# Attention in front of two MLPs: loads in another order, products of zeros at the start, transposes and values a unit further behind, the first activation amid the last units

## The chip, the cores and the metric

The kernel runs on one core of a Trainium2 chip. The metric is the device time of one execution in microseconds (us). Before the change the median of three runs is 593.6 us.

## What is computed

Attention over a window of 16 positions plus 24 block summaries, then an MLP with an ELU, then a mixture of eight experts of which each token takes one.

```python
def _attn_ref(q, k, v):                      # (2, 8, 768, 64)
    k_sum = k.reshape(B, H, nb, 32, D).max(axis=3)
    v_sum = v.reshape(B, H, nb, 32, D).mean(axis=3)
    scores_l = scale * np.matmul(q, k.transpose(0, 1, 3, 2))      # kept where |i - j| < 16
    scores_s = scale * np.einsum('bhsd,bhnd->bhsn', q, k_sum) + np.log(32)
    a = softmax(concatenate([scores_l, scores_s]))
    return np.matmul(a, np.concatenate([v, v_sum], axis=2))
def _moe_ref(x, w_in, w_out):                # x (1536, 512), w_in (512, 2048)
    h = x @ w_in
    g = np.where(h > 0.0, h, np.exp(np.minimum(h, 0.0)) - 1.0)
    return g @ w_out
# _moe2_ref: per token the expert of the largest logit, relu(x @ w1[e]) @ w2[e], scaled by two gates
```

## The kernel before

Attention runs as 24 units, six to each of four phases (batch times half of the heads). In a unit TensorE makes the scores, VectorE their maxima, ScalarE the exponentials, VectorE the norm; TensorE then transposes the probabilities (two units behind the scores), ScalarE copies them, and TensorE multiplies them by the values (three units behind). Once a phase TensorE also makes the block means of the values, ScalarE places them beside the first unit's values, and a DMA shares them with the other units of the phase. The queue of SyncE issues loads and these sharings in program order, and a sharing waits for its means, so the loads behind it wait too. Amid the units ScalarE and VectorE split the first weight chunks of the MLP into a high and a low part, and behind unit 23 TensorE begins the MLP's first products (`up`). The MLP's 48 steps and the experts follow.

Of the kernel before, what the change touches and what calls it, by code (L numbers as in the profile page):

```python
# [7 lines left out]
ALU = mybir.AluOpType  # L8
ACT = mybir.ActivationFunctionType
# [22 lines left out]
def build_kernel(nc, q, k, v, consts_in, consts_bf, w_in, w_out, gates, w_gate, w1, w2, out):  # L32
# [74 lines left out]
    with ctx:  # L107
# [3 lines left out]
        def sem(name):  # L111
            return ctx.enter_context(nc.semaphore(name))
# [73 lines left out]
        def region(start, end):  # L186
# [84 lines left out]
            gates_in xs_split x_low0 x_ready l1_done h_neg h_exp g_full g_high g_ready l2_done row_act  # L271
            row_dve x2t_psum x2t_sb lg_done rt rt_exp rt_e pick_ready rank_psum placed x2_out scattered
            tb guess_step guess_ready again_hi again_lo table_ready idx_in gi_first gi_ready oi_ready wsplit_hi wsplit_lo xs_psum xs_high
            xs_ready eh_done relu_act relu_dve et_psum hs_high hs_ready y_sb slot_done scale_ready cum_init""".split()
        (consts, cst_in, bf_in, k_copied, kq_ready, q_zero, ksum_done, ksum_ready, vm_done, vm_sb,
         s_psum, max_raw, n_max, p_exp, p_eps, p_inv, p_norm, pt_psum, pt_sb, av_done, o_sb, zero_sent, zero_in, w_high, w_low_early, w_low,
         gates_in, xs_split, x_low0, x_ready, l1_done, h_neg, h_exp, g_full, g_high, g_ready, l2_done, row_act,
         row_dve, x2t_psum, x2t_sb, lg_done, rt, rt_exp, rt_e, pick_ready, rank_psum, placed, x2_out, scattered,
         tb, guess_step, guess_ready, again_hi, again_lo, table_ready, idx_in, gi_first, gi_ready, oi_ready, wsplit_hi, wsplit_lo,
         xs_psum, xs_high, xs_ready, eh_done, relu_act, relu_dve, et_psum, hs_high, hs_ready, y_sb, slot_done,  # L280
         scale_ready, cum_init) = (sem(n) for n in names)
        k_in = [[sem(f"k_in{b}{p}") for p in range(PAIRS)] for b in range(B)]
        q_in = [[sem(f"q_in{h}{i}") for i in range(QPIECE)] for h in range(PHASES)]
        vm_shared = [sem(f"vm_shared{h}") for h in range(PHASES)]
# [10 lines left out]
        IN_AT = {11: 0, 12: 1, 19: 2}  # L295
        XSPLIT_AT = {15: 0, 16: 1, 17: 2, 18: 3}
        OUT0_AT = 20
        KSUM_AT = {3: (0, 2), 4: (0, 3), 9: (1, 0), 10: (1, 1), 14: (1, 2), 15: (1, 3)}
        MEANS_AT = {2: 0, 7: 1, 13: 2, 19: 3}
        VM_DIRECT = (1, 1, 1, 1)  # L300
        POOL_BEHIND = 4
        FIRST_UP = {UNITS - 1: 0, UNITS + 1: 1}
        XSPLIT_F = {8: 0, 9: 1, 10: 2, 11: 3}

# [8 lines left out]
        def _(sp):  # L313
# [3 lines left out]
            def load_q(h, piece):  # L317
                sp.dma_start(qd[:, h, piece, :, :], q[h, piece, :, :, :]).then_inc(q_in[h][piece], 16)
# [6 lines left out]
            def share_means(h):  # L325
                done, n = sum(VM_DIRECT[:h + 1]), VM_DIRECT[h]
                sp.wait_ge(vm_sb, done)
                if h >= 2:
                    sp.wait_ge(av_done, (h - 1) * UPP)
                first = h % 2 * UPP  # L330
                src = vW[KEYS:COLS, first:first + 1, :, :].rearrange("p a j c -> p a (j c)")
                dst = vW[KEYS:COLS, first + n:first + UPP, :, :].rearrange("p a j c -> p a (j c)")
                sp.dma_start(dst, src.broadcast_to([NB, UPP - n, DM])).then_inc(vm_shared[h], 16)
# [19 lines left out]
            load_k(0, 2)  # L353
            load_k(0, 3)
            load_q(1, 0)
            share_means(0)
            for u in range(UPP, 2 * UPP):
                load_v(u)
            load_q(1, 1)
            load_k(1, 0)  # L360
            load_k(1, 1)
            load_q(2, 0)
            share_means(1)
            for u in range(2 * UPP, 3 * UPP):
# [3 lines left out]
            load_q(2, 1)  # L368
            for c in range(2):
                load_w(c)  # L370
            share_means(2)
            load_q(3, 0)
            for u in range(3 * UPP, UNITS):
                load_v(u)
            load_q(3, 1)
# [197 lines left out]
        def _(pe):  # L573
# [92 lines left out]
                                 c == 0 and x is x_hi and w is win_hi, c == DC - 1 and w is win_lo)  # L666
                ins.then_inc(l1_done, 1)

            for i in range(UNITS + 3):
                if i < UNITS:  # L670
                    scores(i)
                if i in MEANS_AT:
                    means(MEANS_AT[i])
                if 0 <= i - 2 < UNITS:
                    turn_p(i - 2)
                if 0 <= i - 3 < UNITS:
                    values(i - 3)
                if i in FIRST_UP:
                    up(FIRST_UP[i])

# [35 lines left out]
            def down(F):  # L716
                g, f = divmod(F, FC)
                if g == 0:
                    pe.wait_ge(w_low, CHUNK_OF["out", f] - EARLY_IN + 1)
                pe.wait_ge(g_ready, F + 1)  # L720
                for j in range(GT):
                    if f == 0 and g > 0:
                        pe.wait_ge((row_act, row_dve)[j % 2], 2 * (g - 1) + j // 2 + 1 + START)
                    for a, w in ((g_hi, wout_hi), (g_hi, wout_lo), (g_lo, wout_hi)):
                        ins = mm(ACC[j][:, :], a[:, F % 2, j * P:(j + 1) * P], w[:, f, :],
                                 f == 0 and a is g_hi and w is wout_hi, f == FC - 1 and a is g_lo)
                ins.then_inc(l2_done, 1)
# [99 lines left out]
        def _(act):  # L827
# [46 lines left out]
            def split_x(g, c):  # L874
                high(x_hi[:, g, c, :], xT[:, g, 1, c, :], xs_split)

            for i in range(UNITS + 2):
                if 0 <= i - 2 < UNITS:
                    copy_p(i - 2)
                if MEANS_AT.get(i) == 0:  # L880
                    place_means(0)
                if i < UNITS:
                    exps(i)
                if MEANS_AT.get(i, 0) > 0:
                    place_means(MEANS_AT[i])
                if i in IN_AT:
                    split_chunk(IN_AT[i])
                if i in XSPLIT_AT:
                    act.wait_ge(o_sb, GROUP_DONE[0])
                    split_x(0, XSPLIT_AT[i])  # L890
                if i == OUT0_AT:
                    split_chunk(EARLY_IN)
# [30 lines left out]

            for F in range(NG * FC):
                g, f = divmod(F, FC)
                act.wait_ge(l1_done, F + 1)
                if F >= 2:
                    act.wait_ge(g_ready, F - 1)
                act.activation(hexp[:, F % 2, :], HB[F % 2][:, :], ACT.Relu, scale=-1.0).then_inc(h_neg, 1)  # L929
                act.wait_ge(h_neg, F + 1)  # L930
                act.activation(hexp[:, F % 2, :], hexp[:, F % 2, :], ACT.Exp, scale=-1.0).then_inc(h_exp, 1)  # L931
                if g == 0 and ("out", f + 1) in CHUNK_OF:
                    split_chunk(CHUNK_OF["out", f + 1])
                act.wait_ge(g_full, F + 1)
                if F >= 2:
                    act.wait_ge(l2_done, F - 1)
                high(g_hi[:, F % 2, :], hexp[:, F % 2, :], g_high)
                if g == 0 and ("in", f + EARLY_IN) in CHUNK_OF:
                    split_chunk(CHUNK_OF["in", f + EARLY_IN])
                if g + 1 < NG and f in XSPLIT_F:  # L940
                    split_x(g + 1, XSPLIT_F[f])
                if g > 0 and f == 0:
                    copy_rows(g - 1)
                if g > 0 and f in ROUTE_ACT:
                    ROUTE_ACT[f](g, 1)
# [56 lines left out]
        def _(dve):  # L1002
# [5 lines left out]
            for count, steps in ((rt, RT), (rt_exp, 2), (tb, 3)):  # L1008
                dve.sem_inc(count, steps)
            dve.memset(cum_bf[:, :, :], 0.0).then_inc(cum_init, 1)  # L1010
            dve.memset(ones8[:, :], 1.0)
            dve.memset(psum_r[:, :, :, :], 1e-9)
            for o in range(2):
# [63 lines left out]
            for r in range(RK):  # L1077
                for j in range(TILES):
                    ins = dve.tensor_copy(kW[:, r, j * HP:(j + 1) * HP, KEYS:COLS], ksum[:, 0, :, :])
                ins.then_inc(ksum_ready, 1)  # L1080
            for i in range(UNITS + 3):
                if 0 <= i - 1 < UNITS:
                    add_eps(i - 1)
                if i < UNITS:
                    maxima(i)
                if 0 <= i - 1 < UNITS:
                    invert(i - 1)
                if i < UNITS:
                    scale_max(i)
                if 0 <= i - 4 < UNITS:  # L1090
                    keep_x(i - 4)
                if 0 <= i - 1 < UNITS:
                    norm(i - 1)
                if i in KSUM_AT:
                    sum_keys(*KSUM_AT[i])
                if i == OUT0_AT + 1:
                    split_chunk(EARLY_IN)
# [102 lines left out]

            for F in range(NG * FC):
                g, f = divmod(F, FC)
                dve.wait_ge(h_exp, F + 1)
                dve.scalar_tensor_tensor(out=hexp[:, F % 2, :], in0=hexp[:, F % 2, :], scalar=-1.0,  # L1204
                                         in1=HB[F % 2][:, :], op0=ALU.add, op1=ALU.max).then_inc(g_full, 1)
                if g == 0 and ("out", f + 1) in CHUNK_OF:
                    split_chunk(CHUNK_OF["out", f + 1])
                dve.wait_ge(g_high, F + 1)
                if F >= 2:
                    dve.wait_ge(l2_done, F - 1)  # L1210
                low(g_lo[:, F % 2, :], hexp[:, F % 2, :], g_hi[:, F % 2, :], g_ready)
                if F == 0:
                    keep_x(UNITS - 1)
                if g == 0 and ("in", f + EARLY_IN) in CHUNK_OF:
                    split_chunk(CHUNK_OF["in", f + EARLY_IN])
                if g + 1 < NG and f in XSPLIT_F:
                    split_x(g + 1, XSPLIT_F[f])
                if g > 0 and f == 0:
                    copy_rows(g - 1)
                if g > 0 and f in ROUTE_DVE:  # L1220
                    ROUTE_DVE[f](g)
                if g == NG - 1 and f == 11:
                    guess_first()
# [186 lines left out]
```

## Time and profile before

| what | value |
|---|---|
| median of three runs | 593.6 us (593.09 to 593.93) |
| the profiled execution's own time | 594.02 us |
| its span in the trace | 592.2 us |
| TensorE (PE) busy, whole span | 539.6 us, 91% |
| VectorE (DVE) busy | 258.6 us, 44% |
| ScalarE (ACT) busy | 258.8 us, 44% |
| from 57.00 to 82.77 us (second half of attention) | PE 23.47, ACT 23.06, DVE 20.73 of 25.77 us |
| from 82.77 to 91.58 us (first `up` to first `down`) | PE 8.81 of 8.81 us |

The span is the time between the first and the last instruction of the one profiled execution; its own time includes what lies around it. Busy time is what an engine spent in instructions; matmuls are pipelined, so a row's duration can overlap the next row. A bracket at the end of a row gives the engine's idle time before it and what ended it.

### The profile page before, as it was taken

Reading aid. Unit: us, or ns where it says so; the run is one execution under the profiler, and the core shown is the slowest. Engines: PE = TensorE matmul, PEld = TensorE weight load, DVE = VectorE, ACT = ScalarE, POOL = GpSimd, SP = SyncE. Lnnn points to the kernel's source line nnn. Section 1 sums busy time; section 2 is a strip of 40 time slices with the busy share of each in tenths; the row PEclk is TensorE's granted clock in tenths of the full one; section 3 lists DMA queues with packets and bytes.
Section 4 is the critical chain, followed back from the end, with each engine's and each line's share of the span. In section 5 each row is a group of like instructions: output and inputs, shape, how many; then the busy total and the mean of one; then the engine's idle time right before and its main releaser. Section 6 shows DMA issues by size and latency. Waiting matters only on the chain.

```text
span 592.2 us, 10442 instructions
## 1 busy us (share of the span) xinstructions
PE 539.6 (91%) x3285; PEld 446.5 (75%) x3286; DVE 258.6 (44%) x559; ACT 258.8 (44%) x561; POOL 97.0 (16%) x193
## 2 busy tenths in 40 slices
PE   3898989999999999999999996069999999999994
PEld 3777878888888888888888885057888887888883
DVE  4675865545432234323124326648122238852211
ACT  1776875556443324334333335046222247752211
POOL 3447690000000000200000200310121111122001
PEclk9998999999999999999999999568999999999998
DMA  8553633333100002100000420399311119810100
GB/s 266 170 157 119 184 93 110 90 90 107 37 0 1 0 2 50 23 0 1 0 1 1 121 94 1 74 322 394 103 53 37 49 46 329 291 36 23 35 18 23
DMA packets 23685, 52.54 MB, mean 89 GB/s; under 512 B 3551, under 2 KB 3759, under 8 KB 23648
## 3 DMA queue, kind: packets, MB, share of 16 engines
q1 hardware_dynamic: 20576, 44.91, 23.8%
q0 software_dynamic: 3072, 7.15, 3.8%
q8 instruction: 22, 0.36, 0.3%
q14 instruction: 15, 0.12, 0.1%
HBM read 44.71 MB, written 7.14 MB: 88 GB/s over the span
## 4 chain that ended last, share of the span: by engine, by line
PE 80%; DVE 5%; ACT 5%; DMA 4%; issue 3%; SPq 1%; POOL 0%; POOLq 0%; DVEq 0%; ACTq 0%
PE bank L575 75%; ACT bank L844 2%; PE bank L766 2%; DMA stage<-in_w_in 1%; DMA estage<-in_w 1%; PE bank L747 1%; DMA qd<-in_q 1%; ACT wexp L837 1%; PE bank L690 1%; PE bank L608 1%; DVE maxr L1032 1%; DVE wexp L1019 1%; DMA xg<-x_rows,gidx 1%; ACT vW L855 1%; DVE probn L1051 0%
## 5 line engine op out<-in xcount | busy, mean ns | idle before, releaser
L575 PE MATMUL bank<-x_hl,win_hi 128*128 128x512 f32 x384 | 118.4, 390 | 0.0
L1204 DVE SCALAR_TENSOR_TENSOR hexp<-hexp,bank 128x512 f32<-128x512 f32 x48 | 33.0, 687 | 142.7 <-ACT hexp L931 142.7
L575 PEld LDWEIGHTS bank<-x_hl,win_hi 128*128 128x128 f32 x384 | 71.9, 188 | 14.9
L929 ACT ACTIVATE hexp<-bank 128x512 f32<-128x512 f32 x48 | 28.7, 597 | 123.4 <-PE bank L575 123.4
L575 PE MATMUL bank<-wexp,xs_hi 128*128 (+1 forms) x240 | 78.8, 410 | 3.3 <-DVE xs_lo L1019 1.4
L575 PE MATMUL bank<-wout_hi,g_hi 128*128 128x512 f32 x192 | 76.1, 396 | 0.7 <-DVE g_lo L1019 0.7
L575 PE MATMUL bank<-wout_hi,g_lo 128*128 128x512 f32 x192 | 74.8, 390 | 0.0
L575 PE MATMUL bank<-wout_lo,g_hi 128*128 128x512 f32 x192 | 74.8, 390 | 0.0
L575 PE MATMUL bank<-x_hl,win_lo 128*128 128x512 f32 x192 | 74.8, 389 | 0.0
L575 PE MATMUL bank<-wexp,hs_hi 128*128 x240 | 58.5, 396 | 1.7 <-ACT hs_hi L837 1.7
L575 PEld LDWEIGHTS bank<-wexp,xs_hi 128*128 128x128 f32 x240 | 46.7, 196 | 15.8 <-issue 3.0
L534 POOL DMA_INDIRECT token_of_place<-tok_id,place x12 | 12.1, 1005 | 277.0 <-DVE place L1168 274.3
L575 PEld LDWEIGHTS bank<-wexp,hs_hi 128*128 128x128 f32 x240 | 44.0, 188 | 10.8 <-issue 2.1
L1019 DVE TENSOR_TENSOR hs_lo<-bank,hs_hi 128x512 fp32r<-128x512 f32 x30 | 19.3, 685 | 71.4 <-ACT hs_hi L837 71.1
L1019 DVE TENSOR_TENSOR wexp<-estage,wexp 128x1024 f32 (+1 forms) x40 | 46.6, 1219 | 6.8 <-ACT wexp L837 6.5
L575 PE MATMUL bank<-wexp,xs_lo 128*128 (+1 forms) x120 | 48.7, 405 | 0.0
L997 ACT ACTIVATE ysb<-bank,xg 128x512 f32<-128x512 f32 x15 | 10.3, 689 | 77.7 <-PE bank L575 77.7
L1019 DVE TENSOR_TENSOR g_lo<-hexp,g_hi 128x512 fp32r<-128x512 f32 x48 | 33.2, 692 | 24.5 <-PE bank L575 14.7
L837 ACT ACTIVATE g_hi<-hexp 128x512 fp32r<-128x512 f32 x48 | 30.4, 632 | 28.7 <-DVE hexp L1204 28.7
L575 PEld LDWEIGHTS bank<-wout_hi,g_hi 128*128 128x128 f32 x192 | 36.1, 188 | 8.2 <-DVE g_lo L1019 1.2
L575 PEld LDWEIGHTS bank<-wout_hi,g_lo 128*128 128x128 f32 x192 | 36.0, 188 | 7.7
L575 PEld LDWEIGHTS bank<-x_hl,win_lo 128*128 128x128 f32 x192 | 36.0, 188 | 7.6
(153 smaller groups left out, 782.3 us busy)
## 6 DMA issues: line engine op xcount, KB each, us to landing
estage<-in_w SPq DMA_DIRECT2D x40, 512.0 KB, 6.2
vW<-in_v SPq DMA_DIRECT2D x24, 192.0 KB, 4.8
stage<-in_w_in SPq DMA_DIRECT2D x16, 256.0 KB, 2.8
stage<-in_w_out SPq DMA_DIRECT2D x16, 256.0 KB, 2.6
kT<-in_k SPq DMA_DIRECT2D x8, 400.0 KB, 6.1
x_rows<-xrow SPq DMA_DIRECT2D x3, 1026.0 KB
qd<-in_q SPq DMA_DIRECT2D x8, 384.0 KB, 6.8
vW<-vW SPq DMA_DIRECT2D x4, 240.0 KB
```

The costliest lines, as they stand in the source:

```text
L534: pool.indirect_dma_start(idxd, IndexOn(ap=place[:, j:j + 1], axis=0), tok_id[:, j:j + 1], None, bounds_check=last_place, oob_is_err=False ...
L575: return pe.matmul(o, l, r, start=start, stop=stop, skip_group_check=True)
L608: ins = pe.transpose(PT[i % 2][0:COLS, s * P:(s + 1) * P], probn[:, i % 2, s, :], ident[:, :])
L690: ins = pe.transpose(banks[j % len(banks)][:, c * P:(c + 1) * P], xrow[:, j, c * P:(c + 1) * P], ident[:, :])
L747: ins = pe.transpose(EX[:, c * P:(c + 1) * P], xg[:, u, c * P:(c + 1) * P], ident[:, :])
L766: ins = pe.transpose(ET[f // 4][:, f % 4 * P:(f % 4 + 1) * P], hs[:, f * P:(f + 1) * P], ident[:, :])
L837: act.activation(dst, src, ACT.Copy).then_inc(signal, 1)
L844: ins = act.activation(o, o, ACT.Exp, bias=nmax[:, r, s:s + 1], scale=SCALE, accum_out=psum_r[:, r, s, 0:1])
L929: act.activation(hexp[:, F % 2, :], HB[F % 2][:, :], ACT.Relu, scale=-1.0).then_inc(h_neg, 1)
L997: act.activation(ysb[:, u, :], EY[u % 2][:, :], ACT.Copy, scale=xg[:, u, DM:DM + 1])\
L1019: dve.tensor_tensor(dst, src, high.bitcast(F32), ALU.subtract).then_inc(signal, 1)
L1204: dve.scalar_tensor_tensor(out=hexp[:, F % 2, :], in0=hexp[:, F % 2, :], scalar=-1.0, in1=HB[F % 2][:, :], op0=ALU.add, op1=ALU.max).then_ ...
```

## The change

Products of zeros: VectorE sets 120 columns of the probabilities' buffer to zero, and TensorE multiplies them by themselves ten times before the first unit. The transposes stand three units behind the scores (two before), the values four (three before). Block means of phases 1 to 3 come one unit later, the key maxima a unit or two earlier. Two loads of values of phase 1 are issued ahead of the first sharing, one load of queries behind two of keys, and one ahead of the third sharing. The exponential and the activation of MLP step 0 stand amid the last units, and the split of the second output weight chunk stands behind the rounding of step 0.

```diff
-        KSUM_AT = {3: (0, 2), 4: (0, 3), 9: (1, 0), 10: (1, 1), 14: (1, 2), 15: (1, 3)}
-        MEANS_AT = {2: 0, 7: 1, 13: 2, 19: 3}
+        KSUM_AT = {2: (0, 2), 3: (0, 3), 7: (1, 0), 8: (1, 1), 13: (1, 2), 14: (1, 3)}
+        MEANS_AT = {2: 0, 8: 1, 14: 2, 20: 3}
+        WARM = 10
+        TURN_BEHIND, AV_BEHIND = 3, 4
+        FIRST_CHAIN = UNITS + 1
...
             load_q(1, 0)
+            load_v(UPP)
+            load_v(UPP + 1)
             share_means(0)
-            for u in range(UPP, 2 * UPP):
+            for u in range(UPP + 2, 2 * UPP):
                 load_v(u)
-            load_q(1, 1)
             load_k(1, 0)
             load_k(1, 1)
+            load_q(1, 1)
...
+            load_q(3, 0)
             share_means(2)
-            load_q(3, 0)
...
+            def warm():
+                pe.wait_ge(warm_zero, 1)
+                for n in range(WARM):
+                    mm(VM[0:COLS, 0:COLS], probn[:, 0, 0, :], probn[:, 0, 0, :], True, True)
+            warm()
-            for i in range(UNITS + 3):
+            for i in range(UNITS + AV_BEHIND):
...
-                if 0 <= i - 2 < UNITS:
-                    turn_p(i - 2)
-                if 0 <= i - 3 < UNITS:
-                    values(i - 3)
+                if 0 <= i - TURN_BEHIND < UNITS:
+                    turn_p(i - TURN_BEHIND)
+                if 0 <= i - AV_BEHIND < UNITS:
+                    values(i - AV_BEHIND)
...
+                if F == 0:
+                    pe.wait_ge(p_norm, UNITS)
+                    pe.wait_ge(pt_sb, UNITS)
+                    pe.wait_ge(o_sb, UNITS - 1)
...
-            for i in range(UNITS + 2):
-                if 0 <= i - 2 < UNITS:
-                    copy_p(i - 2)
+            for i in range(UNITS + TURN_BEHIND):
+                if 0 <= i - TURN_BEHIND < UNITS:
+                    copy_p(i - TURN_BEHIND)
+                if i == FIRST_CHAIN:
+                    negative_exp(0)
...
                 high(g_hi[:, F % 2, :], hexp[:, F % 2, :], g_high)
+                if F == 0:
+                    split_chunk(CHUNK_OF["out", 1])
...
+            dve.memset(probn[:, 0, 0, :], 0.0).then_inc(warm_zero, 1)
...
-                if 0 <= i - 4 < UNITS:
-                    keep_x(i - 4)
+                if 0 <= i - AV_BEHIND - 1 < UNITS:
+                    keep_x(i - AV_BEHIND - 1)
+                if i == FIRST_CHAIN + 1:
+                    activate(0)
```

`negative_exp` and `activate` are the two halves of the ELU, moved into functions: ScalarE's relu and exponential, and VectorE's add and maximum.

## Rows read from the trace of the kernel before

**Rows 1.** Timeline of TensorE: start, duration, shape; scores of units 0 and 4.

```profile
9.62 1.90 PE L575 MATMUL bank<-kW,qb 128*128 128x120 f32 x8
...
20.45 1.05 PE L575 MATMUL bank<-kW,qb 128*128 128x120 f32 x8
```

**Rows 2.** Timeline of ScalarE: exponentials of units 3, 4; a copy; a weight chunk.

```profile
22.11 0.34 ACT L844 ACTIVATE bank<-bank,nmax 128x120 f32<-128x120 f32 x1 [0.51 <-DVE nmax L1036]
...
24.59 0.34 ACT L844 ACTIVATE bank<-bank,nmax 128x120 f32<-128x120 f32 x1 [0.51 <-DVE nmax L1036]
...
33.76 0.60 ACT L863 ACTIVATE probT<-bank 120x512 f32<-120x512 f32 x1 [2.35 <-PE bank L608]
...
51.33 0.63 ACT L837 ACTIVATE win_hi<-stage 128x512 fp32r<-128x512 f32 x1 [4.85 <-DMA stage<-in_w_in]
```

**Rows 3.** Timeline of SyncE's queue: the second sharing, the first weight chunks.

```profile
36.88 0.83 SPq L333 DMA_DIRECT2D vW<-vW  x1
...
42.90 1.61 SPq L342 DMA_DIRECT2D stage<-in_w_in  x2
```

More of the change, by code:

```diff
@@ L273, in build_kernel @@
             tb guess_step guess_ready again_hi again_lo table_ready idx_in gi_first gi_ready oi_ready wsplit_hi wsplit_lo xs_psum xs_high
-            xs_ready eh_done relu_act relu_dve et_psum hs_high hs_ready y_sb slot_done scale_ready cum_init""".split()
+            xs_ready eh_done relu_act relu_dve et_psum hs_high hs_ready y_sb slot_done scale_ready cum_init warm_zero""".split()
         (consts, cst_in, bf_in, k_copied, kq_ready, q_zero, ksum_done, ksum_ready, vm_done, vm_sb,
@@ L280, in build_kernel @@
          xs_psum, xs_high, xs_ready, eh_done, relu_act, relu_dve, et_psum, hs_high, hs_ready, y_sb, slot_done,
-         scale_ready, cum_init) = (sem(n) for n in names)
+         scale_ready, cum_init, warm_zero) = (sem(n) for n in names)
         k_in = [[sem(f"k_in{b}{p}") for p in range(PAIRS)] for b in range(B)]
@@ L875, in split_x, with negative_exp @@
                 high(x_hi[:, g, c, :], xT[:, g, 1, c, :], xs_split)
-            for i in range(UNITS + 2):
-                if 0 <= i - 2 < UNITS:
-                    copy_p(i - 2)
+            def negative_exp(F):
+                act.wait_ge(l1_done, F + 1)
+                if F >= 2:
+                    act.wait_ge(g_ready, F - 1)
+                act.activation(hexp[:, F % 2, :], HB[F % 2][:, :], ACT.Relu, scale=-1.0).then_inc(h_neg, 1)
+                act.wait_ge(h_neg, F + 1)
+                act.activation(hexp[:, F % 2, :], hexp[:, F % 2, :], ACT.Exp, scale=-1.0).then_inc(h_exp, 1)
+            for i in range(UNITS + TURN_BEHIND):
[3 more added lines that the diff above has]
+                    negative_exp(0)
                 if MEANS_AT.get(i) == 0:
@@ L925, in _ @@
                 g, f = divmod(F, FC)
[L926 to L932, printed above, removed]
+                if F > 0:
+                    negative_exp(F)
+                if g == 0 and F > 0 and ("out", f + 1) in CHUNK_OF:
                     split_chunk(CHUNK_OF["out", f + 1])
@@ L1080, in _, with activate @@
                 ins.then_inc(ksum_ready, 1)
-            for i in range(UNITS + 3):
+            def activate(F):
+                dve.wait_ge(h_exp, F + 1)
+                dve.scalar_tensor_tensor(out=hexp[:, F % 2, :], in0=hexp[:, F % 2, :], scalar=-1.0,
+                                         in1=HB[F % 2][:, :], op0=ALU.add, op1=ALU.max).then_inc(g_full, 1)
+            for i in range(UNITS + AV_BEHIND):
                 if 0 <= i - 1 < UNITS:
@@ L1202, in _ @@
                 g, f = divmod(F, FC)
[L1203 to L1207, printed above, removed]
+                if F > 0:
+                    activate(F)
+                    if g == 0 and ("out", f + 1) in CHUNK_OF:
+                        split_chunk(CHUNK_OF["out", f + 1])
                 dve.wait_ge(g_high, F + 1)
@@ L1213, in _ @@
                     keep_x(UNITS - 1)
+                    split_chunk(CHUNK_OF["out", 1])
                 if g == 0 and ("in", f + EARLY_IN) in CHUNK_OF:
```

## The prediction

> The change acts in the attention stage, the first 91 us; behind it TensorE is dense, so a gain there should reach the end whole. What bounds that stage is mostly not TensorE but the loop between ScalarE's exponentials and VectorE's maxima: two exponentials of units start 2.48 us apart, with 0.51 us of waiting for the scaled maxima [rows 2]. Neither order of work in that loop changes.
>
> The products of zeros should raise the clock for the first scores, whose eight products take 1.90 us cold and 1.05 us later [rows 1]. But they end several microseconds before the queries arrive, so I count only about half of three units: 1.2 us. One more unit between norm and transpose removes ScalarE's 2.35 us wait for the transpose behind the block means [rows 2], and shorter ones elsewhere.
>
> Most of that is given back. ScalarE then waits 4.85 us for the first weight chunk [rows 2], which lands 14.5 us after the second sharing of means is issued at 36.88 us [rows 2, 3]. That sharing now comes one unit later in the order, costing 2.48 us of what was won ahead of it. Estimate: the sharing is issued 1.5 us earlier, the chunk lands 1.5 us earlier, and ScalarE just waits longer for it. In the second half the looser order saves another 1.5 us of waits. At the end of the stage the first activation is early, but its rounding still stands behind the last copy of probabilities, so TensorE waits about 0.7 us. Sum: -1.5 - 1.5 + 0.7 = -2.3 us, 591.3 us.
>
> The strongest way to slower: during the longer wait for the weight chunk TensorE idles, its clock falls, and two units run at the cold price, with the third and fourth sharings and their loads a unit later as well; then the stage ends 2.5 us later, at 596.1 us.
>
> I predict 591.3 us, with a range of 587.8 to 594.8 us; chances: faster by over 0.2% 0.63, within 0.2% 0.20, slower by over 0.2% 0.17.

## The result, and the profile after

The kernel became a little slower.

| what | before | after |
|---|---|---|
| median (20 runs each) | 593.98 us (591.14 to 597.03) | 596.18 us (593.87 to 599.10) |
| ratio, with its 95% interval | | 1.0034 [1.0018, 1.0051] |
| the profiled execution's own time / its span | 594.02 / 592.2 us | 595.0 / 593.2 us |
| TensorE / VectorE / ScalarE busy | 539.6 / 258.6 / 258.8 us | 539.3 / 260.1 / 258.1 us |
| first `up` to first `down` of the MLP | 82.77 to 91.58 us | 81.45 to 92.39 us |

From the first `down` to the end of the span both traces take the same: 592.2 - 91.58 = 500.6 us and 593.2 - 92.39 = 500.8 us. So the difference between these two traces, 0.81 us, lies in the attention stage. In the traces of the eight kernels of this document that later part takes 498.8 to 501.6 us, so it can't be excluded that it holds some of the rest. The medians differ by 2.2 us, and single executions of one kernel scatter by 5 to 6 us, so the traces are read for where time moved, the medians for how much.

The stage is cut into three stretches by four moments that every kernel has: the first exponential (of unit 0), the first exponential of unit 12, the first exponential of unit 23, and the first `down`. Before (view: busy time by stretches; columns: stretch and its length, then for PE, PEld, DVE, ACT, POOL busy time and instructions, granted clock of TensorE, busy share of the DMA engines, GB/s):

```profile
12.45:52.34 39.89, 33.63 (x608) 29.06 (x608) 24.81 (x73) 26.38 (x116) 20.91 (x69) 1.00 0.59 187
52.34:83.28 30.94, 28.64 (x408) 24.07 (x408) 23.75 (x68) 27.76 (x115) 23.55 (x58) 0.94 0.42 123
83.28:91.58 8.30, 8.30 (x79) 6.42 (x78) 4.90 (x11) 5.82 (x16) 4.68 (x10) 1.00 0.16 50
```

After, the same view:

```profile
12.12:49.15 37.03, 28.79 (x494) 25.36 (x493) 24.38 (x72) 25.45 (x115) 20.52 (x68) 0.96 0.64 206
49.15:82.95 33.80, 29.78 (x505) 26.09 (x506) 25.13 (x68) 27.46 (x115) 26.96 (x66) 0.94 0.30 80
82.95:92.39 9.44, 8.48 (x96) 6.75 (x94) 4.90 (x13) 6.02 (x17) 1.29 (x3) 1.00 0.37 120
```

The first stretch is 2.86 us shorter, the second 2.86 us longer, the third 1.14 us longer. With the first exponential 0.33 us earlier the sum is -0.33 - 2.86 + 2.86 + 1.14 = +0.81 us. The number behind POOL's is the granted clock of TensorE: it is 0.94 in the second stretch of both kernels, so the clock does not set them apart there.

The first stretch. The scores of units 0, 1 and 2 (timeline of TensorE, after) answer to [rows 1]; the clock rises amid unit 1 now:

```profile
9.28 1.90 PE L580 MATMUL bank<-kW,qb 128*128 128x120 f32 x8
...
11.38 1.39 PE L580 MATMUL bank<-kW,qb 128*128 128x120 f32 x8
...
12.81 1.05 PE L580 MATMUL bank<-kW,qb 128*128 128x120 f32 x8
```

ScalarE's rows (timeline, after) answer to [rows 2], and a fourth row is new:

```profile
19.85 0.34 ACT L859 ACTIVATE bank<-bank,nmax 128x120 f32<-128x120 f32 x1 [0.51 <-DVE nmax L1060]
...
32.11 0.60 ACT L878 ACTIVATE probT<-bank 120x512 f32<-120x512 f32 x1 [0.49 <-PE bank L613]
...
48.14 0.63 ACT L852 ACTIVATE win_hi<-stage 128x512 fp32r<-128x512 f32 x1 [5.83 <-DMA stage<-in_w_in]
...
55.03 0.60 ACT L878 ACTIVATE probT<-bank 120x512 f32<-120x512 f32 x1 [1.93 <-PE bank L613]
```

The wait for the copy behind the second means shrank from 2.35 to 0.49 us. But the wait for the first weight chunk grew from 4.85 to 5.83 us: ScalarE reaches the split of unit 11 earlier than the chunk can follow, since the chunk stands behind the second sharing in the queue. The queue's rows (timeline of SyncE, after) answer to [rows 3]: the sharing moved by 1.52 us only.

```profile
35.36 0.84 SPq L336 DMA_DIRECT2D vW<-vW  x1
...
41.40 1.64 SPq L345 DMA_DIRECT2D stage<-in_w_in  x2
```

The second stretch begins with TensorE, which had run dry behind that wait (timeline of TensorE, after):

```profile
43.37 0.60 PE L613 MATMUL bank<-cst,probn 128*120 128x128 f32 x4
49.51 1.12 PE L580 MATMUL bank<-probT,vW 120*64 120x64 f32 x16 [5.54 <-ACT probT L878]
50.56 0.58 PE L580 MATMUL bank<-cst_bf 67*128 67x480 bf16 x1
50.94 1.90 PE L580 MATMUL bank<-kW,qb 128*128 128x120 f32 x8
52.77 1.64 PE L580 MATMUL bank<-vW,cst 96*24 96x64 f32 x96
54.34 0.65 PE L613 MATMUL bank<-cst,probn 128*120 128x128 f32 x4
```

It restarts at half its clock (1.90 us for the scores), makes the means of phase 2, now due in just this unit, and only then the transpose for which ScalarE waits 1.93 us. From the first exponential of unit 12 to that of unit 15 the changed kernel takes 58.64 - 49.15 = 9.49 us, the kernel before 60.40 - 52.34 = 8.06 us: 1.43 us lost. A second loss follows at VectorE, in the scaling of four maxima for each partition (its timeline, after):

```profile
60.90 1.09 DVE L1060 TENSOR_SCALAR nmax<-maxr 128x4 f32<-128x4 f32 x1
...
64.30 1.09 DVE L1060 TENSOR_SCALAR nmax<-maxr 128x4 f32<-128x4 f32 x1
...
67.70 0.17 DVE L1060 TENSOR_SCALAR nmax<-maxr 128x4 f32<-128x4 f32 x1
70.17 1.17 DVE L1060 TENSOR_SCALAR nmax<-maxr 128x4 f32<-128x4 f32 x1
```

Alone this takes 0.17 us. The three long ones end 0.02 to 0.03 us behind a subtraction of GpSimd, 60.70 to 61.96, 64.11 to 65.37 and 70.04 to 71.32 (its timeline, after):

```profile
60.70 1.26 POOL L493 TENSOR_TENSOR x_hl<-xT,x_hl 128x512 fp32r<-128x512 f32 x1 [1.00 <-ACT x_hl L852]
...
64.11 1.26 POOL L493 TENSOR_TENSOR x_hl<-xT,x_hl 128x512 fp32r<-128x512 f32 x1 [0.46 <-ACT x_hl L852]
...
70.04 1.28 POOL L493 TENSOR_TENSOR x_hl<-xT,x_hl 128x512 fp32r<-128x512 f32 x1
```

Before, GpSimd was held up for 5.98 us ahead of 63.41 and its subtractions were further on when the maxima came: three scalings were clearly delayed there too, but took 0.74 to 0.79 us (timeline of VectorE, before):

```profile
67.72 0.74 DVE L1036 TENSOR_SCALAR nmax<-maxr 128x4 f32<-128x4 f32 x1
...
70.76 0.79 DVE L1036 TENSOR_SCALAR nmax<-maxr 128x4 f32<-128x4 f32 x1
...
73.86 0.79 DVE L1036 TENSOR_SCALAR nmax<-maxr 128x4 f32<-128x4 f32 x1
```

From unit 15 to unit 19 the changed kernel takes 71.38 - 58.64 = 12.74 us, the kernel before 71.59 - 60.40 = 11.19 us: 1.55 us lost, and the scalings of those units took 3.52 us against 1.87 us. From unit 19 to unit 23 both take about the same (11.57 and 11.69 us).

The third stretch: before, TensorE had no idle time between the first `up` and the first `down`. After, one unit's transposes and values more stand there, 1.14 us of work, and the last ones have waits of 0.96 us in all (timeline of TensorE, after):

```profile
89.53 0.60 PE L613 MATMUL bank<-cst,probn 128*120 128x128 f32 x4
90.06 0.69 PE L580 MATMUL bank<-probT,vW 120*64 120x64 f32 x16
91.01 0.69 PE L580 MATMUL bank<-probT,vW 120*64 120x64 f32 x16 [0.27 <-ACT probT L878]
92.39 0.47 PE L580 MATMUL bank<-wout_hi,g_hi 128*128 128x512 f32 x1 [0.69 <-issue]
```

Together they make the way from the first `up` to the first `down` 10.94 us instead of 8.81. Since the first `up` now starts 1.50 us ahead of unit 23's exponential (0.51 before), 1.14 us of that are left in the stretch.

### The profile page after: what moved, and what is told of

Read it like the earlier page. It is cut to its first block, busy times and chain, and to the rows that moved or that the text cites. A ratio compares the mean times of both kernels' runs of the same rounds, so it can differ in the third digit from the quotient of the medians.

```text
span 593.2 us, 10484 instructions
## 1 busy us (share of the span) xinstructions
PE 539.3 (91%) x3305; PEld 448.8 (76%) x3306; DVE 260.1 (44%) x560; ACT 258.1 (44%) x561; POOL 97.2 (16%) x193
## 4 chain that ended last, share of the span: by engine, by line
PE 79%; ACT 6%; DVE 5%; DMA 4%; issue 3%; SPq 1%; POOLq 0%; DVEq 0%; POOL 0%; ACTq 0%
PE bank L580 75%; ACT bank L859 3%; PE bank L781 2%; DMA estage<-in_w 1%; DMA stage<-in_w_in 1%; DVE maxr L1056 1%; PE bank L762 1%; ACT wexp L852 1%; PE bank L701 1%; DMA qd<-in_q 1%; DVE nmax L1060 1%; DMA xg<-x_rows,gidx 1%; PE bank L613 1%; DVE wexp L1043 1%; ACT vW L870 1%
## 5 line engine op out<-in xcount | busy, mean ns | idle before, releaser
L580 PE MATMUL bank<-wexp,xs_hi 128*128 (+1 forms) x240 | 77.4, 404 | 2.5 <-DVE xs_lo L1043 1.4
L852 ACT ACTIVATE wexp<-estage 128x1024 f32 (+1 forms) x40 | 39.8, 1055 | 6.6 <-DMA estage<-in_w 6.6
```

What stands on the lines that cost most here:

```text
L580: return pe.matmul(o, l, r, start=start, stop=stop, skip_group_check=True)
L852: act.activation(dst, src, ACT.Copy).then_inc(signal, 1)
```

## The experiments

Theory A: the loss is the tail. Theory B: what the change wins is lost at ScalarE's wait for the first weight chunk, and at what hangs on it. Theories C and D came with the last two kernels. The first four kernels share 27 runs of the kernel before (median 593.2 us), the last two 23 (593.26 us); each ratio is to those.

### Transposes and values two and three units behind again

```diff
-        TURN_BEHIND, AV_BEHIND = 3, 4
+        TURN_BEHIND, AV_BEHIND = 2, 3
```

> The changed kernel with the transposes two and the values three units behind again; all else of the change stays. Theory A (the loss is the tail: one unit's transposes and values more behind the first products of the MLP, 1.2 us, and the first activation's rounding behind the last copy, 0.96 us of waits): the first down-product starts within 0.2 us of the last values, near 90.5 us instead of 92.39, and the time falls to 593.5 to 594.5 us. Theory B (what the change won is lost at ScalarE's wait for the first weight chunk, and the larger lag won part of what was won): the waits for copies behind the means come back, the second sharing is issued near 37 us instead of 35.36, the chunk lands near 50 us, and what the tail saves is lost again: first down-product at 92 to 92.6 us, 595.5 to 596.5 us.

Measured: 600.25 us, ratio 1.0119 [1.0076, 1.0163]; first `down` at 98.42 us. Both theories missed the size: undoing the lag alone costs more than the whole change did. The tail shrank, 89.46 to 98.42 us being 8.96 us, but the stretches ahead of it grew to 39.75 and 37.09 us. Two things are seen there. ScalarE's waits for transposes are back (2.72 us for the copy at 59.05 us, 3.32 us for the one at 88.97 us). And the values of phase 1 stand close behind their means, which came a unit later and were not moved back (timeline of TensorE of this kernel):

```profile
38.28 0.69 PE L580 MATMUL bank<-probT,vW 120*64 120x64 f32 x16 [0.99 <-issue]
...
42.38 0.69 PE L580 MATMUL bank<-probT,vW 120*64 120x64 f32 x16 [1.79 <-issue]
```

What released them is not shown by these rows ("issue"). The times fit the means: ScalarE places them from 37.08 to 38.18 us, just ahead of the first row, and the second row starts 4.17 us behind the issue of the sharing at 38.21 us, where in the changed kernel a wait that the trace puts down to the sharing ended 4.04 us behind its issue (39.40 and 35.36 us). So the lag is not the part that loses, and the later means don't pay without it. Theory A falls as the main cause.

### Splits of the first two weight chunks three units later

```diff
-        IN_AT = {11: 0, 12: 1, 19: 2}
+        IN_AT = {14: 0, 15: 1, 19: 2}
```

> The changed kernel with ScalarE's splits of the first two weight chunks amid units 14 and 15 instead of 11 and 12, so that they stand behind the chunk's landing near 48 us. Theory B (the lead of 3.2 us melts because ScalarE stands 5.83 us for the chunk, TensorE idles 5.54 us and runs cold behind it): the wait is gone, the clock stays whole between 40 and 60 us, the exponentials of unit 14 start near 51.5 us instead of 55.52, and the first down-product 3 to 4 us earlier, near 89 us; 592 to 593.5 us. Theory A (the tail) or a bound by the second half's maxima and splits: the wait moves to other loads or to the later units, the first down-product moves by less than 1 us, 595 to 596.5 us.

Measured: 587.85 us, ratio 0.9916 [0.989, 0.9941]; first `down` at 86.40 us. The three stretches of this kernel (same view and columns as above):

```profile
13.09:44.72 31.63, 28.92 (x490) 25.64 (x490) 23.72 (x71) 24.93 (x115) 18.89 (x62) 1.00 0.59 177
44.72:76.89 32.17, 28.71 (x511) 25.07 (x510) 24.61 (x70) 28.07 (x115) 25.70 (x64) 1.00 0.51 152
76.89:86.40 9.51, 8.55 (x96) 6.78 (x95) 4.99 (x13) 6.02 (x17) 4.53 (x10) 1.00 0.29 98
```

The wait is gone, the clock stays whole in all three stretches, and unit 12 starts 31.63 us behind unit 0 instead of 37.03. ScalarE goes from unit to unit without the chunk (its timeline, this kernel, first exponentials of units 11 and 12):

```profile
42.25 0.34 ACT L859 ACTIVATE bank<-bank,nmax 128x120 f32<-128x120 f32 x1 [0.51 <-DVE nmax L1060]
...
44.72 0.34 ACT L859 ACTIVATE bank<-bank,nmax 128x120 f32<-128x120 f32 x1 [0.51 <-DVE nmax L1060]
```

Theory B holds, with more than it had claimed (592 to 593.5 us). The tail is about as long as with the whole change, 9.51 us. The next wait that shows is one of TensorE, 1.34 us ahead of 51.23 us, for queries that GpSimd copies.

### Block means a unit earlier, as before

```diff
-        MEANS_AT = {2: 0, 8: 1, 14: 2, 20: 3}
+        MEANS_AT = {2: 0, 7: 1, 13: 2, 19: 3}
```

> The changed kernel with the block means of phases 1 to 3 at units 7, 13 and 19 as before; all else stays. Theory B: the second sharing is issued one unit (2.5 us) earlier, near 33 us, the chunk lands near 45.6 us, ScalarE's wait for it shrinks from 5.83 to about 3.3 us, and the first down-product comes 2 to 2.5 us earlier, near 90 us: 593.5 to 594.5 us. Theory A: the unit of the means does not matter, first down-product within 0.7 us of 92.39, 595.5 to 596.5 us.

Measured: 592.74 us, ratio 0.9989 [0.9967, 1.0011]: the loss is gone, no gain is resolved. The execution in the trace took 595.01 us, 2.3 us above the median, so its rows do not show what the runs gained. Its stretches are 36.27, 33.32 and 9.56 us. The mechanism was partly other than expected: the sharing was issued at 34.80 us, not near 33: TensorE stood 1.24 us amid these means (a wait that the trace puts down to nothing; by the program it is one for their values), and the chunk was split at 47.94 us instead of 48.14; ScalarE's wait still shrank to 3.71 us, since ScalarE came later. The first two stretches together are 69.59 us, 1.24 us less than the 70.83 us that both the kernel before and the changed one take. Four scalings of the maxima took 1.10 to 1.16 us in this execution, one more than in the changed kernel's.

### The MLP's second product behind the last values

```diff
-        FIRST_UP = {UNITS - 1: 0, UNITS + 1: 1}
+        FIRST_UP = {UNITS - 1: 0, UNITS + 3: 1}
```

> The changed kernel with the MLP's second product (12 matmuls, about 2.9 us) behind the last values instead of amid them, so that the last copy and the rounding of step 0 run beside it. Theory A: the waits of 0.27 and 0.69 us before the first down-product go, it starts near 91.4 us instead of 92.39, and the time falls by about 1 us, to 595.2 us. Theory B: the same 1 us at most; more than 1.5 us would say that the tail holds more than its waits.

Measured: 594.93 us, ratio 1.0035 [1.0011, 1.006], against 1.0034 for the change as it is. The waits before the first `down` went (91.37 us, none before it), but a wait of 0.71 us for the last copy came in place of their 0.96 us; the third stretch is 9.22 us instead of 9.44. So the edit moved the waits more than it removed them, and the runs resolve no gain; what the tail would take without any wait was not tried. The execution in the trace took 591.97 us, 3 us below the median. Only two scalings of the maxima were long in it (1.10 and 1.09 us), and its second stretch took 32.80 us instead of 33.80.

### The kernel before with the same later splits

The edit is that of the second experiment, in the kernel before.

> The kernel before with only the splits of the first two weight chunks moved from units 11 and 12 to 14 and 15. Theory B (the change itself wins some 3 us by unit 12 and more slack for the means, and it is this wait that eats it): here the block means at unit 13 still wait for their values until near 51.5 us and the copies still stand behind them, so moving the splits is worth 1 to 2 us only: ratio to the kernel before 0.996 to 0.999, against 0.9916 for the same edit in the changed kernel. Theory C (the rest of the change is worth nothing, and the later split is worth the same to both): ratio 0.988 to 0.992.

Measured: 593.17 us, ratio 0.9997 [0.9979, 1.0014]. The wait for the chunk is gone here too, but what it hid comes out: ScalarE's copies wait behind the means of phases 2 and 3 (timeline of ScalarE of this kernel).

```profile
53.16 0.60 ACT L863 ACTIVATE probT<-bank 120x512 f32<-120x512 f32 x1 [2.53 <-PE bank L608]
...
71.06 0.60 ACT L863 ACTIVATE probT<-bank 120x512 f32<-120x512 f32 x1 [1.79 <-PE bank L608]
```

Its stretches are 35.44, 34.22 and 8.82 us: 4.45 us shorter, then 3.28 us longer than before. Theory C falls: the later split is worth nothing that the runs resolve without the change (somewhat less than the 0.996 to 0.999 of theory B) and about 1.2% with it (0.9916 against 1.0034).

### TensorE kept busy through the wait

```diff
+                if i == 13:
+                    pe.wait_ge(vm_sb, 2)
+                    for n in range(22):
+                        mm(VM[:, 0:P], ident[:, :], ident[:, :], True, True)
                 if 0 <= i - AV_BEHIND < UNITS:
                     values(i - AV_BEHIND)
```

> The changed kernel with 22 products of the identity by itself on TensorE in the 5.54 us in which it waits for the copy behind the weight chunk; ScalarE's wait stays. Theory D (what the longer wait costs beyond itself is the clock: TensorE restarts at half speed for some 3.5 us): the values behind the wait take 0.69 instead of 1.12 us and the scores 1.05 instead of 1.90, the exponentials of unit 14 start near 54 us instead of 55.52, the first down-product near 91 us, the time falls by 1.5 to 3 us to a ratio of 0.998 to 1.001. Theory B without the clock (only the wait itself counts): less than 0.7 us, ratio 1.002 to 1.004.

Measured: 596.33 us, ratio 1.0044 [1.0023, 1.0065]: no gain. The clock did stay whole (view: busy time by stretches, this kernel; the granted clock stands behind POOL's pair):

```profile
46.00:49.00 3.00, 3.00 (x29) 3.00 (x28) 0.00 (x0) 0.00 (x0) 0.00 (x0) 1.00 1.01 381
49.00:53.00 4.00, 2.46 (x32) 2.21 (x32) 0.33 (x2) 2.85 (x11) 3.29 (x9) 1.00 0.33 123
```

against the changed kernel:

```profile
46.00:49.00 3.00, 0.00 (x0) 0.00 (x0) 0.00 (x0) 0.86 (x2) 1.49 (x6) 0.53 0.91 346
49.00:53.00 4.00, 3.50 (x37) 3.13 (x41) 2.35 (x7) 4.00 (x19) 3.66 (x7) 0.50 0.01 4
```

From unit 12 to unit 14 this execution took 56.42 - 51.16 = 5.26 us instead of 6.37, and the whole second stretch 32.69 instead of 33.80 us: 1.11 us, as the clock's part of the loss would have it. But the chunk was split at 50.15 us, the stretch ahead of it was 38.33 instead of 37.03 us, and the runs show no gain at all. Theory D falls as a cause of the total; the two intervals leave room for a gain of about 1 us at most.

## Why the prediction was wrong

Forecast were 591.3 us, 2.3 us less than before; the kernel became 0.34% slower by the ratio of its runs (medians 596.18 and 593.98 us), outside the range given. Behind the attention stage both traces take the same (500.6 and 500.8 us), as the forecast had it; what the traces show of the loss lies in that stage.

**The main cause.** What the change won was held up at one wait, ScalarE's for the first weight chunk of the MLP, and lost behind it. ScalarE works in program order, and the split of the first weight chunk stands amid unit 11 of the 24 units of attention. The chunk stands in the load queue behind the second sharing (the DMA that hands the block means to the other units), which the change puts one unit later. So ScalarE, now earlier, waited 5.83 us for the chunk (4.85 before), and TensorE idled 5.54 us. Of 4.6 us that the change was ahead at unit 8, 3.2 us were left at unit 12, and the second half of the stage then took 2.9 us longer than before and its end 1.1 us. With only the splits of the first two chunks moved three units on, the changed kernel took 587.85 us (ratio to the kernel before 0.9916 [0.989, 0.9941], where the change as it was had 1.0034), while the same move in the kernel before took 593.17 us (0.9997). So the change held about 0.8% over an equally edited kernel, and its place for the splits hid it. That it came out slower rather than even is shown in part: with only the block means back at their old units the kernel took 592.74 us (0.9989 [0.9967, 1.0011]), so the later means cost about 0.45%.

In the forecast's own terms: it added -1.5 us at the chunk, -1.5 us in the second half and +0.7 us at the end; the traces have -3.2, +2.9 and +1.1 us.

**Products of zeros, forecast to save 1.2 us on three units: right as far as the trace goes.** From the first scores to the first means TensorE took 13.78 - 8.91 = 4.87 us instead of 15.63 - 9.24 = 6.39 us, 1.5 us less. No run without them was made.

**Transposes a unit later, forecast to remove ScalarE's wait of 2.35 us behind the means: right in mechanism.** 0.49 us were left of it. Together with the start it put unit 8 at 32.73 - 12.12 = 20.61 us behind unit 0 instead of 37.37 - 12.45 = 24.92 us, 4.3 us gained. With the transposes and values put back alone the kernel took 600.25 us, 0.85% more, though its values then stand close behind the later means.

**Most of it given back at the chunk, with the sharing 1.5 us earlier: right for the sharing** (36.88 to 35.36 us), too low for the chunk (51.33 to 48.14 us, 3.2 us earlier: it was split 12.8 us behind the sharing's issue, not the 14.5 us that were carried over from before).

**The second half to save another 1.5 us: this is the step that failed.** It took 33.80 instead of 30.94 us from unit 12 to unit 23. The forecast saw only waits that a looser order removes there; it took the order of things behind the chunk for given, and the loop between exponentials and maxima for unchanged. The trace puts the 2.86 us in two places. Behind the longer wait TensorE restarted at half its clock with the means of phase 2 ahead of the transpose, and ScalarE waited 1.93 us: 1.43 us were lost by unit 15. Then three scalings of the maxima in that loop took 1.09 to 1.17 us each instead of 0.17, because GpSimd's subtractions, released earlier, started just ahead of them; before, the delayed scalings took 0.74 to 0.79 us. From unit 15 to unit 19 that lost 1.55 us. That the GpSimd part costs the total was only read from the trace, not tried. The number of such scalings also differs between the traced executions (four with the block means back, two with the MLP's second product moved), so how much of the loss is theirs stays open.

**The end of the stage to lose 0.7 us: right in direction, 1.14 us by the trace** (from the first exponential of unit 23 to the MLP's first `down` 9.44 us instead of 8.30). TensorE's waits there were 0.27 and 0.69 us, 0.96 us together. The forecast left out the work of one more unit behind the last exponential, 1.14 us of TensorE's time; 0.99 us of the two were hidden, since the MLP's first product began that much earlier. With its second product put behind the last values that stretch took 9.22 us, a wait of 0.71 us came in place of the 0.96 us, and the ratio was 1.0035: no gain. It took 9.2 to 9.6 us in all five kernels with the larger lag and 8.3 to 9.0 us in the three with the smaller.

**The way to slower that was named, at 596.1 us,** came within 0.1 us of the time by luck: its reason, the fallen clock, is not the main one. The mean granted clock of the second half was 0.94 before and after, and with TensorE kept busy through the wait the clock stayed whole and the kernel took 596.33 us.

Open: the traces show 0.81 us of the 2.2 us between the medians; the rest is within the scatter of single executions and was not placed. The order of loads and the early activation were not tried by themselves.

## What to carry to other kernels

A gain ahead of an in-order wait on a transfer is worth only what the transfer moves with it: look at what the transfer is queued behind, and move the instruction that waits (here three units on) together with whatever is sped up. Two edits can be worth more together than the sum of both: here the change alone cost 0.34%, the later splits alone gave nothing that the runs resolve (0.03%), and both together gave 0.84%. So a change of several parts is judged best with the next wait taken out of its way. More slack between engines has its price at the end of the pipeline: each step of lag leaves one more unit's transposes and values there, here 1.14 us of TensorE's time.

## What the runs showed of the hardware

A scaling of 128x4 numbers by VectorE that started 0.13 to 0.20 us behind a subtraction of GpSimd took 1.09 to 1.17 us and ended 0.02 to 0.03 us behind it, three times in the changed kernel; alone it took 0.17 us. The Trainium skill, page "SBUF — State Buffer", section "Who interferes with whom", says that such an instruction of VectorE can need the port pair that it shares with GpSimd, and that the second to come is then blocked until the first is done; the trace agrees.

In the changed kernel TensorE's granted clock was 0.50 (1.2 GHz of 2.4) from 49 to 53 us, around the end of 5.54 us of idle time at 49.51 us. In the kernel before it fell as well, to 0.57 on average between 53 and 57 us, behind an idle time of 1.56 us that ended at 51.49 us. In the kernel that runs 22 products through the wait it stayed at 1.00 from 46 to 53 us with 1.54 us of idle time at the end of the wait.
